# Whole 128-row products for the first four chunks of a fused convolution and two-MLP kernel

### Which function is being tuned?

```python
w = softmax(weight)                          # (8 heads, 7 taps), 24 features a head
x = sum(w[h, k] * x_pad[s + k] for k in range(7))
h = x @ moe_w_in;   x = (max(h, 0) ** 2) @ moe_w_out
h = x @ moe2_w_in;  x = max(0.01 * h, h) @ moe2_w_out
```

### Which lines change?

For the first four chunks the 128 main features of tile 0 are multiplied as whole 128-row products, from a copy of the weights of its own (`w_first`, an extra load, staged in `y_rest` and kept in the place of the second MLP's first quarter until that comes); the last 64 features follow in pairs. The exchanged features of tile 0 are no longer made on ScalarE but copied by DMA, high and low part together. The first quarter of the weights is cut in two pieces: unit 2 at once, units 0 and 1 later in the first tile, since they are first used in the second. The convolution no longer waits for the taps' sums, which VectorE adds between two of its steps and GpSimd finishes; the diagonals are made by half rows (seven operations for four). Six zero products ahead of `first_rest` become eight, five behind it become two. The emptying of the first `y_ps` and `rest_ps` sums comes one pair earlier.

```diff
--- before.py
+++ after.py
-WARM_UP = 6
-KEEP_WARM = 5
+WARM_UP = 8
+KEEP_WARM = 2
...
+        first_stage = y_rest[A][:, :].rearrange("p (a b c) -> p a b c", a=2, b=2)
+        first_hi, first_lo = (w[B][:, 0:2, 0:2, :] for w in (win_hi, win_lo))
...
+        PIECES = ([(A, 0, slice(2, 3))] + [(A, q, slice(0, UNITS)) for q in range(1, QUARTERS)] + [(A, 0, slice(0, 2))]
+                  + [(B, q, slice(0, UNITS)) for q in range(QUARTERS)])
...
@@ sync
+            def load_first():
+                sp.dma_start(first_stage, w_first).then_inc(first_loaded, 16)
+
+            def load_in(k):
+                if k >= 2:
+                    sp.wait_ge(win_lo_ready, k - 1)
+                sp.dma_start(staged(k), piece(w_in, k)).then_inc(stage_in_loaded[k % 2], 16)
...
             load_x(0)
-            for q in range(2):
-                load_in(q)
-                load_out(q)
+            load_first()
+            load_in(0)
+            load_out(0)
+            load_in(1)
+            load_out(1)
             next_x(1)
-            copy_first_lo()
+            copy_across(A, 0)
             load_in(2)
             load_in(3)
             load_out(2)
             load_out(3)
+            load_in(4)
             copy_across(A, 1)
...
@@ tensor
             def up_first():
 
-                pairs = range(RING // 2)
-
-                def step(unit, w, v, start=False, stop=False):
-                    return [product(A, p, 0, False, unit, w, v, start, stop) for p in pairs]
-
+                t = inp[buffer(A, 0)]
+
+                def main(p, w, v, start=False, stop=False):
+                    for c in (2 * p, 2 * p + 1):
+                        done = nc.tensor.matmul(h_ps[c][:, :], w[:, c // 2, c % 2, :], t[:, v, 0, :],
+                                                start=start, stop=stop)
+                    return done
+
+                def rest(p, w, v, start=False, stop=False):
+                    return product(A, p, 0, False, 2, w, v, start, stop)
+
+                pe.wait_ge(first_hi_ready, 1)
+                pe.wait_ge(in_hi_ready[A], 1)
+                for p in range(2):
+                    main(p, first_hi, HI, start=True)
+                pe.wait_ge(first_lo_ready, 1)
+                for p in range(2):
+                    main(p, first_lo, HI)
+                pe.wait_ge(in_lo_ready[A], 1)
+                for p in range(2):
+                    main(p, first_hi, LO)
                 pe.wait_ge(win_hi_ready, 1)
-                pe.wait_ge(in_hi_ready[A], 1)
-                step(0, HI, HI, start=True)
+                pe.wait_ge(in_rest_hi_ready[A], 1)
+                rest(0, HI, HI)
                 pe.wait_ge(win_lo_ready, 1)
-                product(A, 0, 0, False, 0, LO, HI)
-                pe.wait_ge(in_lo_ready[A], 1)
-                step(0, HI, LO)
-                pe.wait_ge(win_lo_ready, 2)
-                product(A, 1, 0, False, 0, LO, HI)
-                pe.wait_ge(in_across_ready, 2)
-                step(1, HI, HI)
-                step(1, LO, HI)
-                pe.wait_ge(in_rest_hi_ready[A], 1)
-                step(2, HI, HI)
-                step(2, LO, HI)
+                rest(0, LO, HI)
                 pe.wait_ge(in_rest_lo_ready[A], 1)
-                step(2, HI, LO)
-                pe.wait_ge(copied[A], 32)
-                for done in step(1, HI, LO, stop=True):
-                    done.then_inc(h_ready, 2)
+                rest(0, HI, LO, stop=True).then_inc(h_ready, 2)
+                rest(1, HI, HI)
+                rest(1, LO, HI)
+                rest(1, HI, LO, stop=True).then_inc(h_ready, 2)
...
@@ scalar
-                nc.scalar.activation(tap_exp[:, k, :], tap_raw[:, k, :], ACT.Exp, bias=tap_neg[:, k:k + 1],
-                                     accum_out=tap_sum[:, k:k + 1]).then_inc(tap_exp_ready, 1)
+                nc.scalar.activation(tap_exp[:, k, :], tap_raw[:, k, :], ACT.Exp,
+                                     bias=tap_neg[:, k:k + 1]).then_inc(tap_exp_ready, 1)
...
-                for to, of in ((LOW, HIGH), (HIGH, LOW)):
-                    nc.scalar.activation(t[to, HI, 1, :], conv[of, :], ACT.Copy,
-                                         scale=tap_inv[of, 0:1]).then_inc(in_across_ready, 1)
...
+            for k in range(TAPS):
+                diagonal(k)
+            split_first_weights_hi()
             split_in_hi(0)
...
+            split_out_hi(0)
+            split_first_hi()
+            split_in_hi(1)
...
+                             5: [lambda: split_in_hi(4)],
                              6: [lambda: split_conv_rest_hi(1)]}, SQUARED)
-            phase(A, CHUNKS, {1: [lambda: leave_psum(0, CHUNKS)]},
-                  {0: [lambda: split_in_hi(4)],
+            phase(A, CHUNKS, {},
+                  {0: [lambda: leave_psum(0, CHUNKS), lambda: split_in_hi(5)],
...
@@ vector
-            invert_sums()
-            for k in range(TAPS):
+            for k in range(2):
                 conv_tap(0, k, 0)
-            split_first_in_lo(0)
+            ve.wait_ge(tap_exp_ready, 2)
+            nc.vector.reduce_sum(tap_sum[:, :], tap_exp[:, :, :], AX_X).then_inc(tap_sum_ready, 1)
+            for k in range(2, 4):
+                conv_tap(0, k, 0)
+            ve.wait_ge(tap_den_ready, 1)
+            nc.vector.reciprocal(tap_inv[:, :], tap_den[:, :]).then_inc(tap_inv_ready, 1)
+            for k in range(4, TAPS):
+                conv_tap(0, k, 0)
+            split_first_weights_lo()
             split_first_main_lo()
-            split_first_in_lo(1)
+            split_in_lo(0)
             split_first_rest_lo()
             split_in_lo(1)
             split_out_lo(0)
...
-                   6: [lambda: split_rest_lo(A, 1)]}, SQUARED)
-            phase(A, CHUNKS, {1: [lambda: leave_psum(A, 0, 0)]},
-                  {0: [lambda: split_in_lo(4)],
+                   6: [lambda: split_in_lo(4), lambda: split_rest_lo(A, 1)]}, SQUARED)
+            phase(A, CHUNKS, {},
+                  {0: [lambda: leave_psum(A, 0, 0), lambda: split_in_lo(5)],
```

More of the change, by code:

```diff
@@ L42, with build @@
 A, B = 0, 1
-def build(nc, x, x_first, x_rest, taps, w_in, w_out, out):
+def build(nc, x, x_first, x_rest, taps, w_first, w_in, w_out, out):
     tiles, _, width = x.shape
@@ L97, in build @@
         tap_unused = sb("tap_unused", [P, 1])
[L99 to L102, removed]
+        tap_raw = sb("tap_raw", [P, 2, TAPS])
+        tap_neg = sb("tap_neg", [P, 2])
+        tap_exp = sb("tap_exp", [P, 2, TAPS])
+        tap_sum = sb("tap_sum", [P, 2])
         tap_den = sb("tap_den", [P, 2])
@@ L126, in build @@
         tap_exp_ready = sem("tap_exp_ready")
-        tap_inv_step = sem("tap_inv_step")
+        tap_sum_ready = sem("tap_sum_ready")
+        tap_den_ready = sem("tap_den_ready")
+        tap_inv_ready = sem("tap_inv_ready")
         tap_w_ready = sem("tap_w_ready")
@@ L131, in build @@
         first_rest_done = sem("first_rest_done")
-        in_across_ready = sem("in_across_ready")
+        first_loaded = sem("first_loaded")
+        first_hi_ready = sem("first_hi_ready")
+        first_lo_ready = sem("first_lo_ready")
         conv_step = [sem(f"conv_step{k}") for k in range(2)]
@@ L169, in build, with piece, staged, pieces_before @@
         WHOLE = CHUNKS - RING
+        PIECES = ([(A, 0, slice(2, 3))] + [(A, q, slice(0, UNITS)) for q in range(1, QUARTERS)] + [(A, 0, slice(0, 2))]
+                  + [(B, q, slice(0, UNITS)) for q in range(QUARTERS)])
+        def piece(w, k):
+            m, q, units = PIECES[k]
+            return w[m][:, q * QP:(q + 1) * QP, units, :]
+        def staged(k):
+            return stage_in[k % 2][:, :, PIECES[k][2], :]
+        def pieces_before(m, q):
+            return q + 1 if m == A else QUARTERS + 2 + q
         def first_phase(n, c):
@@ L209, in copy_across @@
                     sp.dma_start(t[to, :, 1, :].bitcast(F32), t[of, :, 0, :].bitcast(F32)).then_inc(copied[m], 16)
-            def copy_first_lo():
-                t = inp[buffer(A, 0)]
-                sp.wait_ge(in_lo_ready[A], 1)
-                for to, of in ((LOW, HIGH), (HIGH, LOW)):
-                    sp.dma_start(t[to, LO, 1, :].bitcast(F32), t[of, LO, 0, :].bitcast(F32)).then_inc(copied[A], 16)
             def next_x(tile):
@@ L241, in _ @@
             load_out(3)
+            load_in(4)
             copy_across(A, 1)
             for q in range(QUARTERS, 2 * QUARTERS):
-                load_in(q)
+                load_in(q + 1)
                 load_out(q)
@@ L276, in up @@
             def up(m, p, n, tile, first=False, last=False):
+                fresh = p == (RING // 2 if first and m == A else 0)
+                second = m == A and isinstance(tile, int) and tile == 1
                 if first and p % QP == 0:
-                    pe.wait_ge(win_lo_ready, m * QUARTERS + p // QP + 2)
-                second = m == A and isinstance(tile, int) and tile == 1
+                    pe.wait_ge(win_lo_ready, pieces_before(m, p // QP))
```

(84 more changed lines are left out.)

### Where does the old version spend its time?

How to read it: one execution, slowest core, us unless ns; L and a number is a source line. 1 busy time by engine, 2 the same in 40 slices (tenths; PEclk the granted TensorE clock), 3 DMA queues, 4 the chain that set the end, 5 groups by cost and what they waited for, 6 DMA issues and landing times.

```text
span 2222.7 us, 52766 instructions
## 1 busy us (share of the span) xinstructions
PE 2215.6 (100%) x19466; PEld 1830.7 (82%) x19466; DVE 1802.8 (81%) x2925; ACT 1450.0 (65%) x2563; POOL 1.7 (0%) x9
## 2 busy tenths in 40 slices
PE   9999999999999999999999999999999999999999
PEld 7888888888888888888888888888888888888887
DVE  8977888778887788887888878888778887788876
ACT  7766666666666666666666666666666666666665
POOL 0000000000000000000000000000000000000000
PEclk9999999999999999999999999999999999999999
DMA  3101001011010110001100011000110110100100
GB/s 124 47 27 33 24 23 28 24 33 33 14 28 24 33 33 17 26 24 33 33 17 26 24 33 33 17 26 24 33 33 17 27 30 26 33 24 24 28 17 25
DMA packets 37301, 65.39 MB, mean 29 GB/s; under 512 B 4512, under 2 KB 8736, under 8 KB 37280
## 3 DMA queue, kind: packets, MB, share of 16 engines
q1 hardware_dynamic: 36768, 64.57, 10.5%
q10 hardware_dynamic: 512, 0.54, 0.1%
HBM read 19.21 MB, written 12.58 MB: 14 GB/s over the span
## 4 chain that ended last, share of the span: by engine, by line
PE 99%; DMA 0%; ACT 0%; issue 0%; ACTq 0%; DVE 0%; DVEq 0%
PE h_ps L264 45%; PE y_ps L264 30%; PE rest_ps L264 20%; PE h_ps L263 1%; PE y_ps L263 1%; PE rest_ps L263 1%; PE rest_ps L329 0%; DMA x_raw_first<-x_first 0%; PE y_ps L363 0%; PE rest_ps L363 0%; ACT act L438 0%; ACT sum_low L490 0%; ACT g_hi L446 0%; DVE y L844 0%; ACTq L547 0%
## 5 line engine op out<-in xcount | busy, mean ns | idle before, releaser
L263 PE MATMUL h_ps<-inp,win_hi 64*128 64x512 f32 x3072 | 1022.1, 386 | 1.0 <-ACT act L438 1.0
L264 PE MATMUL h_ps<-inp,win_hi 64*128 64x512 f32 x3072 | 1022.1, 386 | 0.0
L446 ACT ACTIVATE g_hi<-g 128x512 fp32r<-128x512 f32 x1024 | 636.0, 633 | 332.7 <-DVE g L734 185.1
L263 PE MATMUL y_ps<-g_hi,wout 64*128 64x512 f32 x2040 | 787.5, 386 | 0.0
L264 PE MATMUL y_ps<-g_hi,wout 64*128 64x512 f32 x2040 | 787.5, 386 | 0.0
L438 ACT ACTIVATE act<-h_ps 128x512 f32<-128x512 f32 x1024 | 554.1, 593 | 353.2 <-PE h_ps L264 349.6
L739 DVE TENSOR_TENSOR g_lo<-g,g_hi 128x512 fp32r<-128x512 f32 x1024 | 686.9, 690 | 107.1 <-ACT g_hi L446 65.0
L264 PEld LDWEIGHTS h_ps<-inp,win_hi 64*128 64x128 f32 x3072 | 565.2, 184 | 118.6
L264 PE MATMUL h_ps<-inp,win_lo 64*128 64x512 f32 x1536 | 592.6, 386 | 0.0
L263 PE MATMUL h_ps<-inp,win_lo 64*128 64x512 f32 x1536 | 592.6, 386 | 0.0
L263 PEld LDWEIGHTS h_ps<-inp,win_hi 64*128 64x128 f32 x3072 | 565.2, 184 | 2.3 <-issue 1.4
(11 more groups left out here) (78 smaller groups left out, 2260.1 us busy)
## 6 DMA issues: line engine op xcount, KB each, us to landing
inp<-inp SPq DMA_DIRECT2D x126, 256.0 KB, 3.7
x_raw<-x_tiles SPq DMA_DIRECT2D x32, 259.0 KB, 3.2
out_tiles<-y SPq DMA_DIRECT2D x31, 256.0 KB, 2.0
x_raw_rest<-x_rest SPq DMA_DIRECT2D x31, 131.0 KB, 3.1
out_tiles<-y_rest SPq DMA_DIRECT2D x31, 128.0 KB, 2.3
stage_in<-w_in_a SPq DMA_DIRECT2D x4, 384.0 KB, 3.9
stage_out<-w_out_a SPq DMA_DIRECT2D x4, 384.0 KB, 4.3
stage_in<-w_in_b SPq DMA_DIRECT2D x4, 384.0 KB, 3.9
```

Of the source, the lines that this page charges most:

```text
L263: nc.tensor.matmul(banks[0][:, :], left[0], right[0], start=start, stop=stop)
L264: return nc.tensor.matmul(banks[1][:, :], left[1], right[1], start=start, stop=stop or stop_high)
L446: nc.scalar.activation(g_hi[:, c % RING, :], g[:, c % RING, :], ACT.Copy).then_inc(g_hi_ready, 1)
```

### How long did it take before?

| what | value |
|---|---|
| time, median of 3 runs | 2224.88 us (2223.05 to 2225.16) |
| the profiled execution's own time | 2224.56 us |
| its span in the profile | 2222.7 us |
| PE (TensorE matmul) busy | 2215.6 us, 19466 instructions |
| DVE (VectorE) busy | 1802.8 us |
| ACT (ScalarE) busy | 1450.0 us |
| share of PE in the chain that ended last | 99% |
| DMA | 65.39 MB, mean 29 GB/s |

### What was predicted before the run?

The prediction took the kernel as bound by TensorE, busy 2215.6 of 2222.7 us, with only the opening and two short idle times to gain from: 2224.9 - 2.2 - 0.6 = 2222.1 us, range 2220.0 to 2224.6.

### Faster or slower?

The edit hardly moved the run time (-0.15%).

The changed kernel takes 2221.39 us as the median of 22 runs (2221.05 to 2222.24); the kernel before, in 22 runs taken beside it, 2225.03 us (2223.05 to 2225.75). The ratio is 0.9985, with a 95% interval of 0.9979 to 0.999: 3.64 us or 0.16% less. The two profiled executions differ by 3.17 us (2224.56 to 2221.39), and their spans by 3.1 us; the profiled execution of the kernel before was itself 0.47 us quicker than the median.

What follows compares the result with a forecast made beforehand.

Steps and rivals of the forecast that it cites:

- no change beyond 0.2%: Whole kernel: time within 0.2% of before, chance 0.84; faster by over 0.2% 0.12, slower 0.04.
- the wait: At 54.66 us: emptying the first sums ahead of need removes TensorE's wait of 0.68 us, worth 0.6 us.
- The opening term: Opening, through the first block: TensorE resumes at about 14.9 us instead of 17.12, worth 2.2 us.
- filling the gap ahead of the diagonal product: Opening: filling more of the 1.03 us gap raises the clock earlier; diagonal product ends before 10 us instead of 10.65.
- The first h product: Opening: expected to start at about 10.2 us, 1.6 us earlier than 11.83, with only two zero products ahead.
- take most of that back: Opening: convolution starts about 0.4 us earlier, but two small steps put into it take back most of that.
- About 4.1 us either way: First block: 12 whole products and 6 pairs against 18 pairs, one every 0.23 us, take the same time.
- forecast idle time behind the block: After the first block: two banks freed early, evacuation starts about 0.7 us before its end; idle 0.5 us, not 1.04.
- The larger work of splitting weights: First tile, ScalarE and VectorE: the added split of weights falls where both have idle time.
- The full copy of the exchanged features: Opening: the copy across, now twice the bytes, is needed only at about 16.3 us and should have landed.
- The slower case: Opening block at half speed, from larger VectorE work or falling clock, loses about 7 us: 2230 us; slower's chance 0.04.

### Why the prediction came out right, and where its terms were off

The 3.64 us have two causes. The larger one, 2.12 us in the profiles, is that the opening no longer holds TensorE up: it resumes behind its first block of products at 15.00 us instead of 17.12. The other, 1.04 us in the profiles and 1.07 us in a run of its own, is that TensorE no longer waits at about 54 us for VectorE to empty the first tile's sums. The parts, measured one on top of another from a kernel before of 2224.60 us (the second row is the one at 54 us, the other three are the opening):

| put into the kernel before, one after another | time, us | worth, us |
|---|---|---|
| 8 and 2 zero products for 6 and 5 | 2223.46 | 1.14 |
| the first sums emptied one pair earlier | 2222.39 | 1.07 |
| the convolution started before the taps' sums | 2221.72 | 0.67 |
| the rest, which gives the changed kernel | 2221.39 | 0.33 |

The rows add up to 3.21 us; the remaining 0.4 us of 3.64 is the difference between two medians of the same kernel before (2225.03 and 2224.60). The first row is the distance of a median from that of a kernel whose runs fall in two groups. The 2221.72 and 2221.39 us come from other series of runs than the first two, and the quick runs of the kernel before took 2223.40 us beside the one series and 2223.06 beside the other; so the 0.67 and 0.33 are uncertain by about 0.3 us. With the early convolution undone in the changed kernel 0.63 us were lost, which bears the third row out.

**The sum and the side.** Forecast were 2222.1 us and no change beyond 0.2%; measured were 2221.39 us and 0.16%. The gain was 3.64 us for a forecast of 2.8. The forecast took what it read from a profile of 2224.56 us (2.2 us in the opening and 0.6 at the wait) off a median of 2224.9. That profile less the 2.12 us of the opening and the 1.04 of the wait gives 2221.40, the measured time (another 0.11 us won between the two places and 0.13 lost behind them cancel). So of the 0.7 us by which the forecast was too high, 0.34 is this choice of base and 0.44 is the wait, which it priced too low; the opening takes 0.08 back. The opening term was right to 0.1 us partly by luck: TensorE started its first block 0.36 us earlier than forecast and took 0.46 us longer from there to where it resumed (5.16 us for 4.7), so two errors cancelled.

**The clock.** The forecast said that filling the gap ahead of the diagonal product would bring the faster pace earlier and let that product end before 10 us. It ended at 9.25. Of 76 runs of the old kernel, 24 lay at 2223.01 to 2223.47 us and 52 at 2224.45 to 2226.79; with the new counts alone, 11 of 11 lay at 2223.23 to 2223.50. In a profile of the old opening that was of the quick kind (a kernel in which only the emptying of the first sums had been moved, far behind the opening), the loads of the diagonal product came every 0.43 us from its start at 5.33 on; in the slower kind they came every 0.85 us until about 8.4. In the five profiles with eight zero products the distances between loads or products shorten between about 4.9 and 6.8 us. So the counts do not make the best opening better, they make a good one come every time (2223.46 us, where the quick runs of the old kernel on that chip took 2223.40). How much of it is owed to the eight ahead and how much to the two behind stays open, since no run changed one count alone; in the slow opening the diagonal product ended at 10.65 us for 9.50 with the new counts, and three zero products at 0.227 us, the number saved behind it, are another 0.68 us. One slow opening was profiled, and TensorE resumed 1.11 us later in it than in the quick one; the still slower runs, up to 2226.79 us, have no profile. Zero products came 0.425 us apart at first and 0.227 later, which fits the levels of 1.2 and 2.4 GHz; the profile's granted clock reads 1.00 in both stretches, so here the level is read from the pace alone. The Trainium skill, "TensorE: Matmul & The Clock Gate", section "What's actually happening", says that the clock is low by default, that activity raises it, and that the moment varies from run to run because the activity window runs freely. The traces agree: one opening met the faster pace at 5.3 us and another at 8.4.

**The first products.** The first h product was put at 10.2 us; it started at 9.84. The step that failed is that two small operations inside the convolution "take most of that back". The rounded input began at 8.93 us for 9.58, 0.65 earlier, and undoing the early start alone cost 0.63 us. The convolution itself started at 3.68 us for 4.33, as soon as its data had landed, which is 0.65 us and not the 0.4 of the forecast; with the two operations inside it took 5.22 us from its first start to its last end, for 5.21 without them, so they took back nothing.

**The block of products.** "About 4.1 us either way" was too short: 18 products start within 4.23 us (9.84 to 14.07) in the changed kernel and within 3.86 us (11.83 to 15.69) before, and the forecast's 4.1 holds one distance of 0.23 us more than these, so that like for like the block takes 4.46 us in the changed kernel and 4.09 before. The place where whole products give way to pairs shows as a wider distance between starts, 12.80 to 13.14 for the usual 0.23. The Trainium skill, "TensorEngine Tiling (Array Packing)", section "Key Properties", says that a change of tiling mode drains the engine, and this row agrees, with about 0.1 us for the step; but the first distance behind a plain wait is nearly as wide (15.00 to 15.30), and no run here changes the mode alone. The forecast idle time behind the block, 0.5 us for 1.04, was met at 0.54 for the reason given: ScalarE's emptying of the first two banks starts at 13.81, 0.65 us before the block ends. The kernel with pairs and with the same counts, convolution and emptying resumed at 15.20 where whole products resumed at 15.00: half a microsecond is won behind the block, but 0.3 us of it is lost because the block is 0.2 us longer (4.23 for 4.03) and starts 0.1 later. So the whole products, for which the change was made, are by the table its smallest part, with their own load, the copied features and the diagonals by half rows in the same 0.33 us.

**The emptied sums.** This term was mis-sized: 0.6 us forecast, 1.07 measured between two kernels that differ in nothing else. The forecast took the idle column at its word (0.68 us). From the last start before the wait to the first after it 1.06 us passed for the usual 0.23, which is 0.83, and two of the next three products started 0.08 us late each (54.66 to 54.97 and 55.20 to 55.51). From the last h product ahead of the place to the first one behind it the kernel before took 3.53 us and the changed kernel 2.49, which is 1.04 us.

**What was set aside.** The larger work of splitting weights cost nothing: the only idle time of over 0.2 us that the profile shows for TensorE's products between 9 and 70 us is the 0.54 behind the block. The full copy of the exchanged features, issued at 10.53 and landing 3.6 us later, was needed at about 16.4 and was not waited for. The slower case, a clock that falls in the pause before the input, did not come: with the early convolution the products of zeros run into the first real ones, and in the kernels with the new counts and a late convolution TensorE stood idle for 0.44 and 0.69 us there and went on at the faster pace.

### What carries over to other kernels?

Judge products of zeros ahead of real work by the spread of many runs: here one third of the runs of the old kernel were 1.8 us quicker than the rest, and the right counts made all of them so. Where several things hold up an opening, price them in combination: the old counts cost about 1.1 us beside a late convolution and 2.4 us in the finished kernel, because each part is hidden behind whichever is last. Take a gain that is read from one profile off that profile's own time, not off the median of other runs. And measure a stall of pipelined products from start to start, less the usual distance, and not by the idle column.

### What did the runs show of the hardware?

- The same opening reached TensorE's faster pace at about 8.4 us in one execution and by 5.3 us in another, after the same six zero products, and TensorE resumed behind its first block 1.11 us later in the former. The runs of the kernel before fall in two groups 1.8 us apart (the median of 52 runs at 2225.18 and of 24 at 2223.38); that the pace makes all of this difference is argued from these two profiles and not shown.
- An idle time shown as 0.68 us was 0.83 us from start to start, and 1.07 us were won when it was removed.
- A whole product of 128 rows and a pair of 64-row ones have the same distance between starts, 0.23 us, so whole products won nothing by themselves; four of them took 0.92 us (10.88 to 11.80).
- In the profile after, the two halves of a pair start 0.11 us apart (51.37 and 51.48), where before they start nearly together, and the busy time of weight loads reads 99% for 82%. This isn't owed to the change: with the old counts, or with the convolution late, the changed kernel's profile shows 0.01 us and 85%. The pace of the pairs is 0.23 us in both. The distance between the two kernels goes from 3.27 us at 57 us to 3.14 at the last product, so the rest of the kernel took 0.13 us longer in this execution than in that of the kernel before; whether the shifted halves are why stays open.
